# Gated recurrence ahead of two expert networks: the state kept a second time with zeros between heads, and the first tiles and weight loads in another order

**Profiler page.** The page is one execution under the profiler, slowest core; times in us unless marked ns, Lnnn a source line. Parts: engine busy times, 40 slices in busy tenths (PEclk is TensorE's granted clock), DMA queues, the critical chain, the costliest instruction groups (busy, mean ns, idle before and its releaser), DMA issues.

```text
span 790.1 us, 13525 instructions
## 1 busy us (share of the span) xinstructions
PE 750.4 (95%) x4808; PEld 647.2 (82%) x4808; DVE 320.9 (41%) x517; ACT 283.3 (36%) x520; POOL 181.6 (23%) x190
## 2 busy tenths in 40 slices
PE   3699999998989999999999999999999999999995
PEld 2588888875569999999999987898888988889885
DVE  4367777746424554555544542121211212112110
ACT  4366666621324453543543542302212122021120
POOL 6244444304710000000000001304214133041241
PEclk9899999999989999999999999999999999999999
DMA  8844554203783443353443533000000000010001
GB/s 285 307 128 124 133 142 124 51 3 98 282 219 111 137 149 101 114 150 104 132 127 108 151 103 93 0 1 31 11 10 30 0 30 10 0 40 0 20 20 40
DMA packets 74414, 73.44 MB, mean 93 GB/s; under 512 B 20192, under 2 KB 62840, under 8 KB 74384
## 3 DMA queue, kind: packets, MB, share of 16 engines
q1 hardware_dynamic: 71312, 63.59, 27.6%
q0 software_dynamic: 3072, 9.46, 3.2%
HBM read 62.86 MB, written 10.18 MB: 92 GB/s over the span
## 4 chain that ended last, share of the span: by engine, by line
PE 63%; issue 19%; POOL 13%; DVE 2%; ACT 1%; DMA 1%; SPq 0%; POOLq 0%; ACTq 0%; DVEq 0%
PE bank L687 9%; PE bank L688 9%; PE bank L689 9%; POOL p_lo L520 7%; PE b_a L687 6%; PE b_a L689 6%; PE b_a L688 6%; PE bank L610 3%; PE bank L569 3%; PE b_a L557 3%; POOL x_sorted L506 3%; POOL out L525 3%; PE bank L601 3%; PE bank L590 3%; PE bank L696 2%
## 5 line engine op out<-in xcount | busy, mean ns | idle before, releaser
L520 POOL TENSOR_TENSOR p_lo<-prod,p_hi 128x512 fp32r<-128x512 f32 x48 | 61.7, 1290 | 460.3 <-ACT p_hi L925 460.3
L922 ACT COPY a_sb<-b_a 128x512 f32<-128x512 f32 x48 | 28.1, 586 | 229.6 <-PE bank L689 229.6
L1225 DVE TENSOR_TENSOR prod<-bank,a_sb 128x512 f32<-128x512 f32 x48 | 33.2, 692 | 171.0 <-ACT a_sb L922 171.0
L887 ACT ACTIVATE h_hi<-b_a 128x432 fp32r<-128x432 f32 x64 | 34.0, 532 | 119.6 <-PE b_a L689 119.6
L1189 DVE SCALAR_TENSOR_TENSOR h_lo<-b_a,h_hi 128x432 fp32r<-128x432 f32 x64 | 38.8, 607 | 88.7 <-ACT h_hi L887 88.7
L1163 DVE TENSOR_TENSOR w_lo<-w_raw,w_hi 128x768 fp32r<-128x768 f32 x72 | 67.7, 957 | 7.0 <-ACT w_hi L866 1.3
L687 PE MATMUL bank<-h_hi,w_hi 128*128 128x432 f32 x192 | 70.3, 366 | 0.0
L687 PE MATMUL b_a<-x_hi,w_hi 128*128 128x432 f32 x192 | 69.8, 363 | 0.0
L688 PE MATMUL b_a<-x_lo,w_hi 128*128 128x432 f32 x192 | 69.2, 361 | 0.0
L689 PE MATMUL b_a<-x_hi,w_lo 128*128 128x432 f32 x192 | 69.2, 361 | 0.0
L688 PE MATMUL bank<-h_lo,w_hi 128*128 128x432 f32 x192 | 69.2, 361 | 0.0
(11 more groups left out here) (176 smaller groups left out, 1404.4 us busy)
## 6 DMA issues: line engine op xcount, KB each, us to landing
w_raw<-sets SPq DMA_DIRECT2D x80, 192.0 KB, 3.1
w_raw<-sets SPq DMA_DIRECT2D x40, 384.0 KB, 3.7
ring_all<-qkvf SPq DMA_DIRECT2D x24, 384.0 KB, 3.5
xs<-x_sorted SPq DMA_DIRECT2D x10, 579.0 KB, 4.4
ring_f<-qkvf SPq DMA_DIRECT2D x24, 192.0 KB, 3.4
ring_all<-qkvf SPq DMA_DIRECT2D x24, 192.0 KB, 2.4
w_sb<-w_t SPq DMA_DIRECT2D x1, 4096.0 KB, 16.8
wo_sb<-w_out SPq DMA_DIRECT2D x1, 1536.0 KB, 21.3
```

Of the source, the lines that this page charges most:

```text
L520: pool.tensor_tensor(p_lo[:, f, :], prod[:, f % 2, :], p_hi[:, f, :].bitcast(F32), ALU.subtract).then_inc(pl_done, 1)
L887: act.activation(h_hi[:, f % 2, :], b_h[f % 2][:, 0:SW], ACT.Relu).then_inc(hh_done, 1)
L922: act.copy(a_sb[:, f % 2, :], b_a[f % 2][:]).then_inc(as_done, 1)
L1225: dve.tensor_tensor(prod[:, f % 2, :], b_b[f % 2][:], a_sb[:, f % 2, :], ALU.mult).then_inc(pr_done, 1)
```

**Old kernel.**

- median of the runs: 791.91 us
- the profiled execution, its own time: 791.89 us
- its span: 790.1 us
- TensorE busy: 750.4 us (95%)
- weight loads busy: 647.2 us (82%)
- VectorE, ScalarE, GpSimd busy: 320.9, 283.3, 181.6 us
- mean granted TensorE clock: 0.985
- chain that ended last: TensorE 63%, issue 19%, GpSimd 13%

**Computes.**

```python
f = 1.0 / (1.0 + np.exp(-f_logit))
for t in range(S):
    state = f[:, :, t, :, None] * state + np.einsum('bhd,bhe->bhde', k[:, :, t], v[:, :, t])
    y[:, :, t] = np.einsum('bhd,bhde->bhe', q[:, :, t], state)
```

**Modification.** The state is kept a second time in `apart`, in which each head of a pair has a whole column block of 128 partitions, with zeros in the other head's 64 partitions. GpSimd writes it in `decay` with one more product, for which it first multiplies the decay factors with a 0/1 mask (`half`, `e_half`). `state_products` takes `apart` as stationary operand and the whole of qT as moving operand. On TensorE scores(s) come ahead of cumulate(s+2), and the embedding is turned within step -1. The first two clamps are done by VectorE. On VectorE, ScalarE and GpSimd pieces of a step and of the preparation change places. SyncE issues the first f, q/k and v in another order, and w3 and w_out in eight pieces each, one piece behind each of 16 tiles' loads, instead of whole ahead of f(4). The diff without the line that declares the new semaphore `half_done`:

```diff
--- before.py
+++ after.py
@@ -144,6 +144,9 @@
     am = early("am", [P, 2, NP, P])
     yT = early("yT", [P, NP * P])
     state = early("state", [P, B, NP, D])
+    apart = early("apart", [P, B, NP, 2, D])
+    half = early("half", [P, 2])
+    e_half = early("e_half", [P, NP, 2])
     s_sum = early("s_sum", [P, NP, D])
     e_all = early("e_all", [P, NT, NP])
     x_tile = early("x_tile", [P, DM])
@@ -303,19 +306,33 @@
                          last_dram[run_of(i, 1), :].rearrange("a (j p) -> p (a j)", p=P),
                          allow_slow_non_contiguous=True).then_inc(last_landed[r], 16)
 
-        for i in range(2):
-            load_f(i, i)
+        def load_w3(k, part):
+
+            rows = bass.ds(k, 1)
+            if part:
+                sp.dma_start(wo_sb[:, rows, :].rearrange("p a n -> p (a n)"),
+                             w_out.rearrange("(k p) n -> p k n", p=P)[:, rows, :].rearrange("p a n -> p (a n)")
+                             ).then_inc(w3_in, 16)
+            else:
+                sp.dma_start(w3_sb[:, rows, :].rearrange("p a n -> p (a n)"),
+                             w3_t.rearrange("(k p) f -> p k f", p=P)[:, rows, :].rearrange("p a n -> p (a n)")
+                             ).then_inc(w3_in, 16)
+
+        load_f(0, 0)
+        load_f(1, 1)
+        load_qk(0, 0)
+        load_f(2, 2)
         sp.dma_start(tau_sb[:], tau).then_inc(small_in, 16)
-        for i in range(RING):
+        load_qk(1, 1)
+        load_v(0, 0)
+        load_f(3, 3)
+        for i in range(2, RING):
             load_qk(i, i)
-            load_v(i, i)
-            if i >= 2:
-                load_f(i, i)
-        sp.wait_ge(pads_done, 2)
+            load_v(i - 1, i - 1)
+        load_v(RING - 1, RING - 1)
+        sp.wait_ge(pads_done, 3)
         for at, rows in SUB:
             sp.dma_start(xs_dram[NTOK + at:NTOK + at + rows, :], zero_rows[0:rows, :]).then_inc(zero_out, 16)
-        sp.dma_start(w3_sb[:], w3_t.rearrange("(k p) f -> p k f", p=P)).then_inc(w3_in, 16)
-        sp.dma_start(wo_sb[:], w_out.rearrange("(k p) n -> p k n", p=P)).then_inc(w3_in, 16)
         load_f(RING, 0)
         save_last(0, 0)
         load_qk(RING, 0)
@@ -333,11 +350,14 @@
             load_qk(i + 2, (u + 2) % RING)
             load_f(i + 3, (u + 3) % RING)
 
-        for u in range(RING):
-            stage(RING + u, u)
-        with sp.Fori(2, NT // RING - 1) as m:
+        def four(m):
             for u in range(RING):
                 stage(m * RING + u, u)
+                load_w3(m * 2 - 2 + u // 2, u % 2)
+
+        four(1)
+        with sp.Fori(2, NT // RING - 1) as m:
+            four(m)
         stage(NT - 4, 0)
         load_v(NT - 3, 1)
         load_last(NT - 6, 2)
@@ -448,7 +468,7 @@
 
         def before_clamp(i, r):
             pool.wait_ge(f_landed[r % 4], (i - r % 4) * 4 + 16)
-            need(pool, lg_done, i - 1)
+            need(pool, lg_done, i if isinstance(i, int) and i == 2 else i - 1)
 
         def clamp(i, r):
             pool.tensor_scalar_max(fc[:, r % 2, :], ring_f[:, r % 4, :], FLOOR).then_inc(clamp_done, 1)
@@ -464,9 +484,13 @@
 
             pool.wait_ge(sum_done, i + 1)
             pool.wait_ge(last_landed[r % 4], (i - r % 4) * 4 + 16)
-            pool.tensor_tensor(state[:, r % 4], s_sum[:],
-                               e_all[:, run_of(i, 1), :].rearrange("p a j -> p (a j)").unsqueeze(2).to_broadcast([P, NP, D]),
-                               ALU.mult).then_inc(s_done, 1)
+            last = e_all[:, run_of(i, 1), :].rearrange("p a j -> p (a j)")
+            pool.tensor_tensor(e_half[:], last.unsqueeze(2).to_broadcast([P, NP, 2]),
+                               half[:].unsqueeze(1).to_broadcast([P, NP, 2]), ALU.mult).then_inc(half_done, 1)
+            pool.tensor_tensor(state[:, r % 4], s_sum[:], last.unsqueeze(2).to_broadcast([P, NP, D]), ALU.mult)
+            pool.wait_ge(half_done, i + 1)
+            pool.tensor_tensor(apart[:, r % 4], s_sum[:].unsqueeze(2).to_broadcast([P, NP, 2, D]),
+                               e_half[:].unsqueeze(3).to_broadcast([P, NP, 2, D]), ALU.mult).then_inc(s_done, 1)
 
         def step(s, r):
             if (i := tile_of(s, 3, 2)) is not None:
@@ -479,14 +503,17 @@
                 scale_q(i, r + 1)
 
 
-        for i in range(2):
-            before_clamp(i, i)
-            clamp(i, i)
-        pool.memset(zero_rows[:], 0.0)
         pool.memset(ks[:, :, :, D:], 0.0)
-        pool.memset(qs[:, :, :, D:], 0.0)
-        pool.memset(ec[:, :, :, D:], 1.0).then_inc(pads_done, 1)
-        pool.memset(state[:], 0.0).then_inc(pads_done, 1)
+        pool.memset(qs[:, :, :, D:], 0.0).then_inc(pads_done, 1)
+        pool.memset(ec[:, :, :, D:], 1.0)
+        pool.memset(state[:], 0.0)
+        alone(pool.memset(half[:], 1.0))
+        alone(pool.affine_select(out=half[:, 0:1], in_=half[:, 0:1], compare_op=ALU.is_ge, fill=0.0, base=HP - 1,
+                                 pattern=[[0, 1]], channel_multiplier=-1))
+        alone(pool.affine_select(out=half[:, 1:2], in_=half[:, 1:2], compare_op=ALU.is_ge, fill=0.0, base=-HP,
+                                 pattern=[[0, 1]], channel_multiplier=1))
+        pool.memset(apart[:], 0.0).then_inc(pads_done, 1)
+        pool.memset(zero_rows[:], 0.0).then_inc(pads_done, 1)
         pool.memset(ones[:], 1.0)
         alone(pool.memset(restart[:], 1.0))
         alone(pool.memset(restart[:, :, 0:1], 0.0))
@@ -558,17 +585,13 @@
                                    qT[g * HP:(g + 1) * HP, r % 2, j, :], start=True, stop=True)
             mm.then_inc(a_done, 1)
 
-        def before_state_products(i):
-
+        def state_products(i, r):
             need(pe, yT_done, i)
             need(pe, s_done, i - B + 1)
-
-        def state_products(i, r):
             for j in range(NP):
                 for g in range(2):
-                    mm = pe.matmul(b_y[g * HP:g * HP + D, j * P:(j + 1) * P], state[g * HP:(g + 1) * HP, r % 4, j, :],
-                                   qT[g * HP:(g + 1) * HP, r % 2, j, :], start=(j == 0), stop=False,
-                                   skip_group_check=True)
+                    mm = pe.matmul(b_y[g * HP:g * HP + D, j * P:(j + 1) * P], apart[:, r % 4, j, g, :],
+                                   qT[:, r % 2, j, :], start=(j == 0), stop=False, skip_group_check=True)
             mm.then_inc(sp_done, 1)
 
         def update_products(i, r):
@@ -622,31 +645,39 @@
                                start=(k == 0), stop=(k == KD - 1), skip_group_check=True)
             return mm
 
+        def turn_emb():
+
+            pe.wait_ge(emb_step, 4)
+            for k in range(KD):
+                mm = pe.transpose(b_x[:, k * E:(k + 1) * E], emb_sq[:, k * P:(k + 1) * P], ident[0:E, 0:E])
+            for j in range(NP):
+                mm = pe.transpose(b_x[:, (KD + j) * E:(KD + j + 1) * E],
+                                  emb_pad[:, 2 * j:2 * j + 2, :].rearrange("p g d -> p (g d)"), ident[0:E, 0:E])
+            mm.then_inc(emb_turned, 1)
+
         def step(s, r):
+            if (i := tile_of(s, 0)) is not None:
+                scores(i, r)
             if (i := tile_of(s, 2)) is not None:
                 cumulate(i, r + 2)
-            if (i := tile_of(s, 0)) is not None:
-                scores(i, r)
-                before_state_products(i)
             if (i := tile_of(s, -1)) is not None:
+                if isinstance(i, int) and i == 0:
+                    pe.wait_ge(en_done, 1)
                 rows_and_logits(i)
             if (i := tile_of(s, 1)) is not None:
+                if isinstance(i, int) and i == 0:
+                    pe.wait_ge(pads_done, 1)
                 turn_qk(i, r + 1)
+                if isinstance(i, int) and i == 0:
+                    turn_emb()
             if (i := tile_of(s, 0)) is not None:
+                if isinstance(i, int) and i == 0:
+                    pe.wait_ge(blank_done, 1)
+                    pe.wait_ge(pads_done, 2)
                 state_products(i, r)
                 update_products(i, r)
                 chunk_products(i, r)
 
-        pe.wait_ge(emb_step, 4)
-        for k in range(KD):
-            mm = pe.transpose(b_x[:, k * E:(k + 1) * E], emb_sq[:, k * P:(k + 1) * P], ident[0:E, 0:E])
-        for j in range(NP):
-            mm = pe.transpose(b_x[:, (KD + j) * E:(KD + j + 1) * E],
-                              emb_pad[:, 2 * j:2 * j + 2, :].rearrange("p g d -> p (g d)"), ident[0:E, 0:E])
-        mm.then_inc(emb_turned, 1)
-        pe.wait_ge(en_done, 1)
-        pe.wait_ge(blank_done, 1)
-        pe.wait_ge(pads_done, 2)
         steps(pe, step)
 
 
@@ -655,7 +686,7 @@
         pe.transpose(b_x[0:1, 0:P], least_e[:], ident[:]).then_inc(least_turned, 1)
 
         def w34(f1):
-            pe.wait_ge(w3_in, 32)
+            pe.wait_ge(w3_in, 32 * KF)
             if f1 >= 4:
                 pe.wait_ge(w34_hi_done, f1 - 3)
                 pe.wait_ge(w34_lo_done, f1 - 3)
@@ -820,10 +851,10 @@
```

(41 more changed lines are left out.)

**Effect.** The edit saved 2.7% of the run time.

The changed kernel takes 770.78 us (median of 4 runs, 769.26 to 771.49); the kernel before took 791.61 us in the same comparison. The ratio is 0.9729 with a 95% interval of 0.9717 to 0.9742. The forecast was 770.3 us. The profiled execution took 771.43 us, with a span of 769.7 us.

A forecast was written before the change was run, and what follows sets the result against it. TensorE was taken as the bound, group behind group, after a stall on the weights. Recurrence 16.7 us shorter from scores(1) plus 4.9 us before it gives 21.6 off 791.89: 770.3 us, range 766.5 to 777 for 8 in 10.

The forecast's parts named there:

- The tile: Steady recurrence tile on TensorE: fewer shape changes shorten it from 6.07 to 5.70 us, range 5.6 to 5.95.
- two modes: If 128x48 and 128x64 were different tiling modes, a tile would keep 0.18 us more, giving 774.4 us.
- Other engines: Steady tiles: VectorE, ScalarE, GpSimd (3.9 us, at most 4.9) and SyncE all fit inside 5.7 us.
- The collision: low_logs and scale_q start together near 3.6; low_logs slows to 1.05 us, leaving copy_kT exactly in time.
- The loop through SyncE: Decay, load_v, load_last, landing, next decay: 5.2 us, 6.4 with the slowest landing; not binding with the median.
- rival B: Late copy_kT or slow landings through SyncE hold tiles at 5.9 to 6.05 us; 775.5 us, chance 0.20.
- Rival D: GpSimd becomes the bound through the product into apart; slower from 3.8 us, 801.6 us at 4.2; chance 0.03.
- The stall: Wait for f(4) behind whole w3 and w_out goes entirely with pieces: 9.1 us gained, bounds 7.5 to 9.1.
- Rival E: f(4) still late and TensorE still stands at every group; only 4.9 us gained, 787 us, chance 0.02.
- The first tiles: Start of the recurrence: scores(1) starts at 21.0 instead of 25.90 us, 4.9 us gained, bounds 2.5 to 6.5.

The follow-up runs named there:

- both ways: Second state alone added to the kernel before: 789.43 us, ratio 0.9964; old single state put back in the changed kernel: 774.50 us, ratio 0.9776.
- two products: Changed kernel with GpSimd's product into apart done twice, once into a spare buffer: 771.90 us, ratio 0.9751.
- five products: Changed kernel with GpSimd's product into apart done five times, four into spare buffers: 812.53 us, ratio 1.0264.
- measured alone: Kernel before with only w3 and w_out loaded in pieces: 783.89 us, ratio 0.9894.
- the first tiles alone: Kernel before with only the new order of first loads, memsets, clamps and embedding, and low_logs ahead of copy_kT: 792.44 us, ratio 1.0007.
- second profile: Changed kernel run once more, nothing altered: 769.80 us, ratio 0.9721.
- w3 whole: Changed kernel with w3 and w_out loaded whole ahead of f(4), as before: 784.22 us, ratio 0.9904.

**Why the prediction was right.**

**The tile.** Forecast 5.70, measured 5.72 us. State products, in weight loads, now take 93.86 - 93.05 = 0.81 us instead of 1.01, but the update products behind them 0.51 instead of 0.46: the gain is 0.15 and not 0.18 us, shown both ways. Cumulate was put at 0.36 us; 91.05 - 90.76 = 0.29 us, and rows behind it take 0.93 us (91.05 to 91.98) instead of 0.86, so 0.36 in all. The sum 5.52 - 0.15 + 0.36 = 5.73 us is what was measured within 0.01 us. The sizes were off by 0.03 us at most, and the mechanism was as forecast. That the idle times belong to the change of shape and not to the groups is shown by cumulate ahead of scores: the same work, 0.20 us more. State products 128x48 and update products 128x64 follow each other without idle time, so the price of 774.4 us for two modes falls. From scores(1) to the end the forecast had 129.6 us, and 130.1 us (21.03 to 151.14) were measured.

**Other engines.** `apart` takes 0.83 us (put at 1.01), e_half 0.20 to 0.30 (put at 0.1), state 0.50. The collision was put on the wrong side: low_logs took its 0.55 us in every steady tile, and it was scale_q that took up to 1.27 us instead of 1.02. copy_kT ended at 99.92, 1.2 us before the next scores at 101.1, so the margin was 1.2 us and not zero. The Trainium skill (SBUF — State Buffer, Who interferes with whom) says that the order of issue decides who blocks; the rows agree, low_logs having started 0.24 us ahead where scale_q took 1.18 us, and 0.45 us ahead (93.14 and 93.59 us) where it took 1.02.

**The loop through SyncE** (decay, load_v, load_last, landing, next decay) was estimated at 5.2 us. With two products the decays that wait for a landing follow each other at 5.8 us on the mean (71.28 to 117.81 us, eight tiles), with five at 8.0 us (29.63 to 165.59 us, seventeen tiles). Less 0.79 us for each added product, one product gives an estimated 4.8 to 5.0 us. In the changed kernel decay waits for s_sum and not for a landing, so the loop did not bind, but of rival B's two causes it was the one with little room: one product more brought it up. Rival D had the wrong mechanism: the wait that decides is not GpSimd's busy time but this loop. With five products, 4.15 us of them, the time was 812.5 us, where D had 801.6 us for 4.2. By the estimate above the kernel would have been slower than before from some 2.5 to 2.7 us for `apart` on (4.8 to 5.0, less 0.83, up to 6.7), not from 3.8.

**The stall.** 9.1 us forecast, 9.0 measured alone. f(4) was late by more than thought: it landed at about 16.5 us, not 11 to 13, and the clamp waited 3.48 us for it. SyncE issued it only at 10.35 us, behind the four stores of zero rows. That cost TensorE nothing: it lists no idle time from scores(0) at 13.51 us on. One step was left out of the prediction: that the first tiles alone would gain nothing, since the parts were summed as if each stood alone. Together the sum holds. Rival E's price falls with it: it kept the 4.9 us of the first tiles (787 us) with f(4) still late, and the kernel with just that took 792.44 us.

**The first tiles.** Scores(1) at 21.03, forecast 21.0; that this came out to 0.03 us is luck. On the way cumulate(0) came at 7.23, not 6.5, because the copy into pick took 1.61 us beside the memset of apart, where 0.29 had stood; bound(0) still started at 8.34 us (put at 8.5), as the two scalings of the embedding took 0.40 us each instead of 0.58 and 0.47. Scores(0) came at 13.51, not 14.2, and turn(1) then took 1.84 us (16.32 to 18.16) where 1.0 was put: the two cancel. The changed kernel's second profile had scores(1) 0.9 us earlier.

That the first tiles run at the lower clock is read from durations. The profile lists a granted clock of 1.00 for them, in the earlier trace rows too (19.00 to 22.30 us), but half a turn took 1.09 or 1.06 us there, as behind the stall of the kernel with w3 whole (1.09 us at a granted clock of 0.50, the lower of the two levels), and takes 0.60 us in the steady tiles.

**What to carry to other kernels.**

Where TensorE is packed and the weight loads list idle time with no releaser but "issue", look at the shapes on both sides of each gap: here each change cost 0.12 to 0.25 us, and moving one group between two neighbours that differ anyway, or padding one operand with zeros, took it away without less work to do. A large load that is needed late goes in pieces behind the small ones that are needed soon, and its stall is worth more, the faster the work ahead of it becomes. Before work is given to an idle engine, follow what its signal releases through the DMA queue: the loop, not the busy time, says how much it can take.

**What the runs showed of the hardware.**

TensorE's weight loads stood still for 0.12 to 0.25 us where the shape of the stationary operand changed between 64 and 128 rows or between 128 columns and fewer. Between 128x48 and 128x64 they did not. A VectorE copy between two places in SBUF took 1.61 us when it started 0.08 us behind a GpSimd memset of 1.48 us, and 0.29 to 0.34 us when it came ahead of it. Which of the two comes first changes with small shifts elsewhere. TensorE's 16 score matmuls took 2.08 us after idle time and 1.16 us when identity matmuls had run in it. By these durations the same kernel reached the higher clock at different times in two profiles, and its scores(1) were 0.9 us apart.
